# A routed mixture on one core: 18 weight slots, gathers first, rows turned inside the second product

### Which function is being tuned?

```python
N, D, E, F = (2304, 512, 8, 1024)
x = np.ascontiguousarray(attn_out.transpose(0, 2, 1, 3)).reshape(B * S, H * D)
x = _moe_ref(x=x, **moe_kwargs)
return _moe2_ref(x=x, **moe2_kwargs)
...
# second mixture, capacity 576 rows for each expert
logits = x @ w_gate
expert_idx = np.argmax(logits, axis=1)
...
h = np.maximum(np.einsum('ecd,edf->ecf', disp, w1), 0.0)
y = np.einsum('ecf,efd->ecd', h, w2)
...
out[i] = gate_w[i] * y[expert_idx[i], pos[i]]
```

### What does the change do?

- Mixture 2 keeps its weights in 18 slots instead of 16, and its table of due pieces runs two pieces further ahead. The room comes from overlaying attention's buffers, and mixture 1's gate rows lie in slots 16 and 17.
- In mixture 2, GpSimd's step g begins with the gather of tile g+2; before, the gather of tile g+3 came after the first half of the pieces and the scatter.
- In mixture 2, TensorE turns the rows of tile g+2 between the two halves of the second product; VectorE does `scaled(g-1)` ahead of `next_rows(g+3)` and `x_split(g+2)`.
- In both mixtures TensorE waits for each piece of `wl` by itself, tile 1's rows have their own buffer, and they are turned between the halves of tile 0's first product.
- The attention gate weights are loaded behind ScalarE's first copy of k, a small exponential runs at the start, the first pieces come two tiles earlier, and the second mixture's gate rows are loaded before the routing.

```diff
-    LAG = 16
+    LAG = 14
+    SLOTS = 2 * PX + 2
...
+            if isinstance(j, int) and j == 1:
+                return [second_rows[:, n, :].rearrange("p (c t) -> p c t", c=DC) for n in range(2)]
+            return xTh[:, :, :], xTl[:, :, :]
...
                     lo, middle, hi = due(m, g)
+                    if m == 1 and reached(g, 1) and ahead:
+                        gather(g + 2)
                     if first:
                         scatter(g - 2)
-                    split(lo, middle)
+                    split(m, lo, middle)
                     if reached(g, 2) and not first:
                         scatter(g - 2)
-                    if ahead:
+                    if m == 0 and ahead:
                         gather(g + 3)
-                    split(middle, hi)
+                    split(m, middle, hi)
...
-            act.wait_ge(k_in[0], 16)
-            act.dma_start(wgate1[:, :, 0:E], wg1.rearrange("(c p) e -> p c e", p=P)).then_inc(s_w, 16)
-            act.dma_start(wgate1[:, :, E:2 * E], wog1.rearrange("(c p) e -> p c e", p=P)).then_inc(s_w, 16)
-            act.dma_start(cap_i[:, :], cap.partition_broadcast(P)).then_inc(s_w, 16)
+            act.wait_ge(s_const, 1)
+            nc.scalar.activation(gate[:, 0:1], zeros[:, 0:1], ACT.Exp)
...
+                    if i == 0 and earlier is not None and not isinstance(e, int):
+                        act.wait_ge(y_done[mixture], earlier)
+                    if i == SLOTS - 2 * PX and earlier is not None:
+                        act.wait_ge(h1_done[mixture], last)
+                    if i == PW + SLOTS - 2 * PX and earlier is not None:
                         act.wait_ge(y_done[mixture], last)
...
-                link(nc.vector.tensor_scalar(near[:, 0:MT], near[:, 0:MT], float(PW), float(PX + PW + m * E * PX),
+                link(nc.vector.tensor_scalar(near[:, 0:MT], near[:, 0:MT], float(PW), float(PX + PW + m * (E * PX + SLOTS - 2 * PX)),
...
                         relu(0, 0)
+                        x_split(1)
                         relu(0, 1)
-                        x_split(1)
...
+                    if m == 1 and reached(g, 1):
+                        scaled(g - 1)
                     next_rows(g + 3)
                     x_split(g + 2)
+                    if m == 1:
+                        return
                     if reached(g, 1):
-                        if m == 0:
-                            next_logits(g - 1, range(E // 2, E))
+                        next_logits(g - 1, range(E // 2, E))
                         scaled(g - 1)
...
-                        pe.wait_ge(wl_here, before + PW)
                         pe.wait_ge(xT_here[m], j + 1)
...
+                        if half == 0:
+                            pe.wait_ge(wl_here, before + c + 1)
...
                         first_product(0, 0, first, before)
+                        rows_T(1)
                         first_product(0, 1, first, before)
-                        rows_T(1)
...
+                    if not nearly and m == 1:
+                        second_product(g, *this, halves=(0,), told=False)
+                        rows_T(g + 2)
+                        second_product(g, *this, halves=(1,))
+                        return
```

More of the change, by code:

```diff
@@ L47, in build @@
     EARLY = PX
-    LAG = 16
+    LAG = 14
     SKIP = 4096
+    SLOTS = 2 * PX + 2
     SCALE = float(DH) ** -0.5
     assert S % CHUNK == 0 and N % (2 * P) == 0 and D == BANK and DH == CHUNK and F == 2 * BANK
-    assert SKIP > N
+    assert SKIP > N and E * D == 4 * PIECE and E * PX % SLOTS + 8 == SLOTS
     x1 = nc.dram_tensor("x1", (N, D), F32, kind="Internal").ap()
@@ L126, in build @@
         ring = sb("ring", [P, RING, PIECE])
-        wh = sb("wh", [P, 2 * PX, PIECE], F32R)
-        wl = sb("wl", [P, 2 * PX, PIECE], F32R)
         gidx = sb("gidx", [P, 1], I32)
@@ L136, in early @@
                 return attention.enter_context(nc.sbuf_tensor(name, shape, dt))
+            early("wh_room", [P, 2 * PX, PIECE], F32R)
+            qin = early("qin", [P, QS, G, 2, 2, DH])
+            early("wl_room", [P, 2 * PX, PIECE], F32R)
+            xrow = early("xrow", [P, XS, G, 2, DH])
+            pT = early("pT", [P, G, P])
             vin = early("vin", [P, VS, 2, G, DH + 1])
-            qin = early("qin", [P, QS, G, 2, 2, DH])
             kin = early("kin", [P, QS, G, 2, 2, DH])
@@ L142, in build @@
             kT = early("kT", [P, G, 2 * P])
-            pT = early("pT", [P, G, P])
             shifted = early("shifted", [P, G, 2, CHUNK])
             probs = early("probs", [P, G, 2, CHUNK])
-            xrow = early("xrow", [P, XS, G, 2, DH])
             lgT = early("lgT", [P, P])
+        wh = sb("wh", [P, SLOTS, PIECE], F32R)
+        wl = sb("wl", [P, SLOTS, PIECE], F32R)
         with ExitStack() as routing:
@@ L157, in build @@
         hTl = sb("hTl", [P, FC, P], F32R)
+        with ExitStack() as head:
+            second_rows = head.enter_context(nc.sbuf_tensor("second_rows", [P, 2, D], F32R))
         unread = sb("unread", [P, 2, D])
@@ L178, in build @@
         late_lg = sb("late_lg", [P, 2, NT, E])
-        wg2_rows = sb("wg2_rows", [P, E, D])
         b01 = bank("b01", 2)
@@ L294, in build, with gate_rows @@
         w2_dram = [w.rearrange("e (c b p) d -> e p c b d", p=P, b=PIECE // D) for w in (w2a, w2b)]
+        def gate_rows(half):
+            return (wh, wl)[half][:, 2 * PX:SLOTS, :].rearrange("p a f -> p (a f)").bitcast(F32)
         def at(x, g):
@@ L304, in result_bank, with split_rows @@
             return b45[:, bass.ds(eng.snap((j % 2) * BANK), BANK)]
+        def split_rows(j):
+            if isinstance(j, int) and j == 1:
+                return [second_rows[:, n, :].rearrange("p (c t) -> p c t", c=DC) for n in range(2)]
+            return xTh[:, :, :], xTl[:, :, :]
         def stand_alone(eng):
@@ L458, in _, with low_parts @@
             x1_tiles = x1.rearrange("(t p) d -> t p d", p=P)
-            def low_parts(c, slot):
+            def low_parts(c, slot, m=0):
                 pool.wait_ge(wh_here, c + 1)
                 if isinstance(c, int):
-                    w = c % (2 * PX)
+                    w = c % (2 * PX) if m == 0 else (c - E * PX) % SLOTS
                     src, high, low = ring[:, slot], wh[:, w], wl[:, w]
                 else:
-                    one = bass.ds(c % (2 * PX), 1)
+                    one = bass.ds(c % (2 * PX) if m == 0 else (c + 8) % SLOTS, 1)
                     src, high, low = ring[:, bass.ds(slot, 1), :], wh[:, one, :], wl[:, one, :]
@@ L474, in _ @@
                     low_parts(t - LAG, (t - LAG) % RING)
-            for c in range(NT - LAG, FIRST):
-                low_parts(c, c % RING)
             def due(m, g):
@@ L483, in due, with split @@
                 return lo, middle, hi
-            def split(lo, hi):
+            def split(m, lo, hi):
                 with pool.If(lo < hi):
                     with pool.Fori(lo, hi) as c:
-                        low_parts(pool.snap(c), c % RING)
+                        low_parts(pool.snap(c), c % RING, m)
             held = [0]
@@ L569, in scatter, with step @@
                                                  bounds_check=N - 1, oob_is_err=False).then_inc(y_out[m], 16)
-                def step(g, ahead=True, first=False):
+                def step(g, ahead=True, first=False, m=m):
                     lo, middle, hi = due(m, g)
+                    if m == 1 and reached(g, 1) and ahead:
+                        gather(g + 2)
                     if first:
                         scatter(g - 2)
-                    split(lo, middle)
+                    split(m, lo, middle)
                     if reached(g, 2) and not first:
                         scatter(g - 2)
-                    if ahead:
+                    if m == 0 and ahead:
                         gather(g + 3)
-                    split(middle, hi)
+                    split(m, middle, hi)
                 def late_scatter(k, m=m, dst=dst, width=width):
@@ L599, in _ @@
                     step(g)
-                step(total - 3, ahead=False)
+                step(total - 3, ahead=(m == 1))
                 step(total - 2, ahead=False, first=True)
@@ L644, in _ @@
                     last.then_inc(even_here, 1)
+                if t == -2:
+                    act.dma_start(wgate1[:, :, 0:E], wg1.rearrange("(c p) e -> p c e", p=P)).then_inc(s_w, 16)
+                    act.dma_start(wgate1[:, :, E:2 * E], wog1.rearrange("(c p) e -> p c e", p=P)).then_inc(s_w, 16)
+                    act.dma_start(cap_i[:, :], cap.partition_broadcast(P)).then_inc(s_w, 16)
                 if 0 <= t < NT - 1:
@@ L655, in _, with round_expert @@
                     round_first(t - LAG)
-            def round_expert(m, e, used, between=None):
+            def round_expert(m, e, used, between=None, earlier=None):
                 mixture, last = used
@@ L663, in round_expert @@
                         between()
```

(68 more changed lines are left out.)

### What does the profiler show before the change?

How to read it: one execution, slowest core, us unless ns; L and a number is a source line. 1 busy time by engine, 2 the same in 40 slices (tenths; PEclk the granted TensorE clock), 3 DMA queues, 4 the chain that set the end, 5 groups by cost and what they waited for, 6 DMA issues and landing times.

```text
span 663.2 us, 15074 instructions
## 1 busy us (share of the span) xinstructions
PE 619.5 (93%) x4226; PEld 499.5 (75%) x4227; DVE 440.2 (66%) x1005; ACT 187.4 (28%) x241; POOL 404.7 (61%) x274
## 2 busy tenths in 40 slices
PE   6998949999999999999999799999999999999595
PEld 5776735788888888888888577888888888888484
DVE  4998857568979999978999654444543454543242
ACT  3776742222231222224323102022024300223320
POOL 1110163995697539798996218573576772469964
PEclk8999975999999999999999869999999999999898
DMA  9999784797466235566564214442444542246631
GB/s 207 235 248 233 199 257 114 257 330 278 162 215 218 95 115 191 164 221 214 195 219 156 69 34 159 160 141 68 164 130 154 198 136 94 65 152 218 211 122 41
DMA packets 81999, 113.35 MB, mean 171 GB/s; under 512 B 30553, under 2 KB 48985, under 8 KB 81840
## 3 DMA queue, kind: packets, MB, share of 16 engines
q1 hardware_dynamic: 67616, 86.00, 42.9%
q0 software_dynamic: 7840, 24.64, 10.9%
q10 hardware_dynamic: 6512, 2.30, 1.3%
HBM read 94.05 MB, written 20.08 MB: 172 GB/s over the span
## 4 chain that ended last, share of the span: by engine, by line
PE 72%; issue 6%; DMA 6%; POOL 5%; DVE 5%; ACT 3%; POOLq 1%; ACTq 0%; DVEq 0%; SPq 0%
PE b L1207 18%; PE b L1208 17%; PE b L1209 17%; POOL wl L468 5%; PE b L1229 4%; DMA ring<-in_moe_w 3%; PE b L1202 2%; PE b L1111 2%; PE b L1089 2%; PE b L1152 2%; PE b L1099 2%; DMA out<-y,sidx 1%; DMA x<-y,sidx 1%; PE b L1131 1%; ACT wh L671 1%
## 5 line engine op out<-in xcount | busy, mean ns | idle before, releaser
L468 POOL TENSOR_TENSOR wl<-ring,wh (+1 forms) x128 | 303.1, 2400 | 25.0 <-ACT wh L671 20.8
L671 ACT CAST wh<-ring 128x1024 f32 (+1 forms) x112 | 113.3, 1049 | 376.5 <-PE b L1209 242.0
L1207 PE MATMUL b<-wh,hTh 128*128 x328 | 132.9, 405 | 3.3 <-POOL wl L468 3.3
L1207 PE MATMUL b<-wh,xTh 128*128 x320 | 130.0, 406 | 1.8 <-issue 1.8
L1209 PE MATMUL b<-wl,hTh 128*128 x328 | 129.1, 394 | 0.0
L1208 PE MATMUL b<-wh,hTl 128*128 x328 | 128.7, 393 | 0.0
L1208 PE MATMUL b<-wh,xTl 128*128 x320 | 127.5, 398 | 0.0
L1209 PE MATMUL b<-wl,xTh 128*128 x320 | 126.0, 394 | 0.0
L994 DVE SCALAR_TENSOR_TENSOR unread<-b,gates,wg_rows 128x512 f32<-128x512 f32 x144 | 99.3, 745 | 0.0
L900 DVE TENSOR_SCALAR h<-b 128x512 f32<-128x512 f32 x80 | 55.3, 695 | 58.2 <-PE b L1209 57.8
L924 DVE CAST hTh<-b 128x512 fp32r<-128x512 f32 x80 | 51.5, 684 | 42.0 <-PE b L1229 40.0
(11 more groups left out here) (178 smaller groups left out, 655.5 us busy)
## 6 DMA issues: line engine op xcount, KB each, us to landing
ring<-in_moe_w SPq DMA_DIRECT2D x128, 512.0 KB, 3.4
vin<-in_v SPq DMA_DIRECT2D x72, 64.0 KB, 4.2
x<-xrow POOLq DMA_DIRECT2D x18, 256.0 KB, 4.6
out<-zeros SPq DMA_DIRECT2D x18, 256.0 KB, 3.8
qin<-in_q SPq DMA_DIRECT2D x6, 512.0 KB, 6.3
kin<-in_k SPq DMA_DIRECT2D x6, 512.0 KB, 6.1
wg_rows<-in_moe_w_gate ACTq DMA_DIRECT2D x1, 2048.0 KB, 7.1
qin<-in_q SPq DMA_DIRECT2D x2, 384.0 KB, 5.3
```

What stands on the lines that cost most here:

```text
L468: nc.gpsimd.tensor_tensor(low, src, high.bitcast(F32), ALU.subtract).then_inc(wl_here, 1)
L671: nc.scalar.copy(dst, ring[:, i % RING]).then_inc(wh_here, 1)
L1207: nc.tensor.matmul(dst, high, weights(wh, *wt), start=start, stop=False)
```

### How long did it take before?

| | before |
|---|---|
| time, median of 3 runs | 663.73 us (663.38 to 665.51) |
| the profiled execution's own time | 665.01 us |
| its span in the profile | 663.2 us |
| busy: TensorE, VectorE, ScalarE, GpSimd | 619.5, 440.2, 187.4, 404.7 us |
| two following turns of hidden rows in mixture 2 begin at | 438.16 and 450.69 us |
| first product of mixture 2 begins at | 392.97 us |
| VectorE's idle before `sidx` (L939), released by the scatter of `out` | 57.2 us, 10 times |

### What was expected?

It took TensorE, without a gap in most 12.53 us steps of mixture 2, as the bound: 664 + 24 + 4 + 3 - 4.5 = 690 us, with the likeliest case put at 684 us, range 650 to 698 us.

### Faster or slower?

Run time went up by 3.9%.

The changed kernel takes 690.12 us, median of 4 runs (688.84 to 691.38), beside 664.27 us (663.38 to 665.51) for the kernel before: a ratio of 1.0388, 95% interval 1.036 to 1.0415. It is 26 us slower. The profiled span is 688.7 us, after 663.2. Of the seven runs of the kernel before beside the first four experiments one was slow (699.73 us); it is left out, and the median of the other six is 663.04 us.

What follows compares the result with a forecast made beforehand.

Steps and rivals of the forecast that it cites:

- a gap of about 3 us: Mixture 2 steps with four pieces due: split rows ready 16.5 us in, TensorE wants them at 13.3 us.
- seven such gaps before the last steps: Mixture 2: seven steps with about 3 us of TensorE gap, two later by another 1.5 us: 24 us.
- 4 us for the clock: Mixture 2: short TensorE gaps may lower the clock too; 4 us left for that.
- about 1 us at the head: At each head the change was to gain about 1 us.
- 3 us net in the last steps: Last steps: the second gap goes, but the late scatter now holds the split too; 3 us net loss.
- 4.5 us gained at the start and at the heads: Up to 2.5 us of the 4.25 us wait for k's copy, and about 1 us at each head.
- Its sum: Whole kernel: 664 + 24 + 4 + 3 - 4.5 = 690 us.
- the first term: Mixture 2 before the last steps: 24 us of TensorE gaps in seven steps, plus 4 us for the clock.
- The discount: Whole kernel: likeliest case put at 684 us instead of 690, as pieces may meet the steps more kindly.
- the strongest way to the other side: Scatters land in time in most steps, both end gaps close, start and heads give 4 us: 649 us; faster had chance 0.27.

Runs made afterwards that it cites:

- the first four experiments: Changed kernel with VectorE's order restored, 654.42 us; GpSimd's order and turn restored, 686.76; both restored, 656.21; kernel before with VectorE's new order alone, 691.5.

### Why the prediction held

The main cause of the 26 us is one move in VectorE's order. In mixture 2 the scaling of a result, which waits until the scatter of the result before has landed, was put ahead of the split of the turned rows and of the copy of the next gather's index. TensorE then idles 30.6 us in nine gaps in front of first products, a wait that the kernel before didn't have. Put back alone, this order brings the changed kernel from 690.1 to 654.4 us; made alone in the kernel before, it gave 691.5 us, where that kernel took 663.0 us beside it.

Point by point, with what the prediction said of each:

- It said that GpSimd's four pieces (9.45 us) and the landing of the scatter end some 14 us into a step, that the split then ends 16.5 us in where TensorE wants it 13.3 us in, and that this is a gap of about 3 us. Measured in the step from 434.29 us: 13.95 us, 16.3 us, and a gap of 3.12 us. The other gaps before the last steps are 2.45 to 2.86 us, but for one of 4.07 us. The forecast counted its times from a step that begins at 438.16 us, as the view of the critical chain has it; the timeline has 438.00 us, so that they are 0.16 us later in the step. At its rounding to whole us the gap stays what it was.
- It said seven such gaps before the last steps, 24 us, and 4 us for the clock. There are six (3.12, 2.45, 2.86, 2.75, 4.07 and 2.65 us, 17.9 us in sum). The clock costs more, 6.9 us over the six: the step with the 3.12 us gap takes 17.39 us, 1.8 us over 12.47 + 3.12, that with 4.07 us 19.17 us, 2.6 us over. From mixture 2's first product to the step of the fifth tile from the end it was 195.4 us (392.97 to 588.40) and is 218.4 us (390.32 to 608.67): 22.9 us more, for 28 us less about 1 us at the head in the forecast. The term was sized some 4 us too high.
- It said 3 us net in the last steps: the gaps of 6.13 and 2.23 us of before against a new one. From the fifth tile from the end to the end of the span it was 74.8 us and is 80.0 us, 5.2 us more. The old gaps are gone, with a third of 1.10 us that the forecast had left out; 3.00, 1.47 and 8.25 us came instead. The 8.25 us gap has the cause that it named: eight pieces between two scatters (622.62 and 643.90 us), and a split that waits for the second to land.
- It said 4.5 us gained at the start and at the heads. Mixture 2 begins 2.65 us earlier, and its head is 0.93 us shorter: 3.6 us in this pair of profiles. Where mixture 2 begins differs by up to 2.5 us between profiles of kernels alike up to there, so this term is checked only roughly.
- Its sum was 690 us and then took off 6 us, because the pieces "may meet the steps more kindly than I assume". Nothing of that came: the measured 690.1 us is the undiscounted sum, partly by luck, as the first term was too high and the others too favourable. The discount had no row behind it.

One mechanism of the loss was seen only in part. The prediction spoke of the split alone. With only the split behind the scaling the kernel took 676.8 us (ratio 1.0212), with only the index behind it 670.96 us (ratio 1.0142), with both 690.12 us (1.0388), with neither 654.42 us (0.9871). The index matters because it closes a loop: the scatter holds the scaling, the scaling holds the index, the index holds the gather, and the gather stands ahead of the next pieces and the next scatter. Going round takes about 17 us against a step of 12.5 us, so steps with pieces that follow one another fall behind. With the index taken out of the loop, the gaps of 2.75 and 4.07 us in such steps became 1.61 and 0.41 us; the gap behind eight pieces stayed, 8.33 us after 8.25. For the same reason the kernel hardly gained when GpSimd's order and the place of the turn were put back with VectorE's new order kept (686.8 us): its trace has two gathers 17.6 us apart (501.44 and 519.00 us), each held by the index; single gaps shrank to 1.1 to 1.7 us, and the longest ones in following steps grew to 4.90 and 10.97 us.

As the strongest way to the other side the prediction named 649 us, through scatters that land in time; that didn't come about. The rest of the change is worth something when it isn't masked: with VectorE's old order the kernel is 1.3% faster than before (654.4 us). Its profiled span is 10.3 us shorter: mixture 2 begins 3.1 us earlier, the stretch from there to the fifth tile from the end is 1.7 us shorter, and the last steps are 5.5 us shorter, with gaps of 3.97 and 1.40 us in place of 6.13, 1.10 and 2.23 us. Without the new gather and place of the turn it was 656.2 us, so these carry little of it; how the rest divides among the extra slots, the waits by piece and tile 1's buffer was not tried.

The Trainium skill ("Trainium Kernel Development and Optimization", section Best Practices) advises to double-buffer for performance. A second `y` with a second `sidx`, which the waiting instruction writes, should let the scaling pass the scatter still under way; no run here tried it, and the order alone gave back the loss.

### What carries over to other kernels?

An engine's program order passes a wait on to everything behind it. Before an operation is moved forward, look up what it waits for (in the kernel before, VectorE idled 57.2 us on the landings of a scatter and hurt nobody, since nothing urgent stood behind the wait) and put what the bottleneck engine reads ahead of it. And follow the move round the loop: if what is held back is the input of the engine whose DMA is being waited for, the delay comes back in the next step. Where rows give a sum, don't take off a discount that no row supports.

### What did the runs show of the hardware?

How long TensorE idled did not alone say whether it restarted at half speed. In the changed kernel, the steps with gaps of 2.45, 2.65 and 2.75 us took only 0.22 us more than an undisturbed step and the gap, and that with a gap of 2.86 us took 1.8 us more (504.21 to 521.31 us); in the kernel before, a gap of 2.23 us was followed by a granted clock of 0.72 from 652 to 658 us. With only the split behind the scaling, gaps of 2.92 and 3.07 us were followed by a granted clock of 1.00 and one of 2.46 us by 0.66 over the next 5 us. Behind the 4.07 us gap the granted clock was 0.50, the lower of the two levels (1.2 of 2.4 GHz). The Trainium skill ("TensorE: Matmul & The Clock Gate", Part 1) says that a gate sets the clock by how busy the engine has been lately, and gives it these two levels; the trace agrees, with 0.50 and 1.00 in the stretches that lie wholly at one level.
